# Local and strided attention: the masks are added by VectorE in PSUM, not by TensorE products

## The chip, the cores and the metric

One NeuronCore of one Trainium2 chip runs the kernel. The metric is the device time of one execution in microseconds (us).

## What is computed

Three layers follow each other for a batch of 4, with 576 tokens each. The change is in the first, attention with 8 heads of 64 over 576 positions:

```python
scores = scale * np.matmul(q, k.transpose(0, 1, 3, 2))
rel = pos[:, None] - pos[None, :]
mask_local = (rel >= 0) & (rel < stride)                                   # stride = 32
mask_strided = (rel >= 0) & (pos[None, :] % stride == pos[:, None] % stride)
masks = np.stack([mask_local if h < H // 2 else mask_strided for h in range(H)], axis=0)
scores = np.where(masks[None, :, :, :], scores, -1000000000.0)
attn = softmax(scores); out = attn @ v
```

Heads 0 to 3 look back over 32 positions, heads 4 to 7 at every 32nd earlier position. The second layer turns x = out (576 x 512) by the angle theta = x @ w_theta, mixes tokens with two 576 x 576 matrices and channels with w_ch. The third is a gated attention of 4 experts with causal masks, of which each token takes two. The output is 4 x 576 x 512 in float32.

## The kernel before

All engines follow one list of steps, written out by hand: a prologue (the first attention layer of batch 0 and the preparation of all weights), three rounds (in each, the channel mix and third layer of batch r-1 beside the first attention layer of batch r, then the token mix of batch r), and an epilogue. Each engine goes through the same list and emits its own part of each step, so the order on each engine is fixed, and semaphores connect the engines. A round is called by its number r from 1 to 3 here.

**First attention layer.** It runs by pairs of heads, p = 0 to 3: pairs 0 and 1 are local, 2 and 3 strided. A local head is cut into 6 blocks of 96 queries, each against up to 128 keys (block 0: 96 keys, as in lines 1183 to 1186). A strided head is reordered so that positions with the same remainder stand together: 18 positions in each of 32 groups, 7 groups (126 positions) to a block, 5 blocks, the last with 72. The scores of one head lie in one `wide` buffer of PSUM (two banks, 128 columns to a block). There are two `wide` buffers, one for each head of the pair, two `turned` buffers of one bank and two `acc` buffers of one bank.

The steps of a pair, and their lines:

- `prep` and `tail`: TensorE turns the raw q and k of the *next* pair into `turned` (lines 1152, 1161); ScalarE and VectorE copy them to `qt` and `kt` in SBUF (lines 736, 883, 888, 889).
- `scores`: TensorE first writes the mask into both `wide` buffers, as a product of a bf16 identity and the bf16 mask (line 1174: three products for each local head of 128, 384 and 256 columns, two for each strided one of 512 and 128). It then waits until `qt` and `kt` are copied, and adds the products of q and k on top of the masks (line 1189).
- `max`: VectorE takes the negative row maximum of each block (line 900); `exp`: ScalarE takes the exponential and its row sum out of `wide`, block by block (line 757). `norm`: VectorE makes the reciprocal (lines 916, 919) and scales head 0 (line 925); POOL scales head 1 (line 689).
- `turn`: TensorE turns the probabilities of the pair *behind* into `turned` (line 1230); ScalarE copies the first half of each to `pt` (line 772), VectorE the second (line 948).
- `values`: TensorE multiplies with v into both `turned` buffers (line 1260), VectorE copies the result to `xt` (line 961). `xu`: ScalarE and POOL split it (lines 783, 704).

**The order of a pair's slot** (function `attention_steps`), where "ahead" is the pair whose scores are made and "behind" the one before it: turn(behind, head 0), scores(ahead), max(ahead, 0), turn(behind, 1), max(ahead, 1), exp(ahead, 0), filling work, values(behind), prep(next pair), norm(ahead, 0), filling work, tail(next), exp(ahead, 1), filling work, norm(ahead, 1), xu(behind), filling work. For VectorE this makes the order: copy `pt`, maximum, copy `pt`, maximum, eviction of the first filling work, copies to `xt`, copy of `kt`, norm. TensorE's `prep` needs both `turned` buffers, and so the two copies to `xt`. The filling work is the rest of the three layers: `channel` (line 1040 on VectorE), `qk`, `v`, and in the prologue the turning of the token matrices (`wtok`, lines 1389, 863, 1108) and warming products (line 1396). In a round, pair 0 begins behind `channel(0)` and its own `tail`, pair 3 is followed by `rank` and `gate` (lines 1076 to 1095, small dependent operations on VectorE) and by the third layer's first unit.

The two causal masks of the third layer are added in the same way (line 1215); the change does not touch them.

## Time and profile before

| | |
|---|---|
| median of 3 runs | 632.44 us (630.7 to 634.88) |
| time of the profiled execution | 630.41 us |
| its span in the profile | 628.6 us |
| busy: TensorE / VectorE / ScalarE / POOL | 89% / 57% / 41% / 20% |
| mean granted TensorE clock | 0.973 of 2.4 GHz |

The span runs from the first to the last recorded instruction; 1.8 us of the execution's time lie around it. The profile's engines are PE (TensorE's products), PEld (its weight loads), DVE (VectorE), ACT (ScalarE), POOL (GpSimd) and SP (SyncE). L900 is line 900 of the kernel. In a timeline a row is one instruction or a few equal ones in a row (xN) with the start, the time from the first start to the last end, and in brackets the idle time before it with what ended it. Instructions on one engine overlap a little: the next can start while the last one is still being finished. float32 products of TensorE are recorded twice each (x24 are 12 products).

### The profile page before, as it was taken

What the parts mean: (1) busy time and instruction counts of PE and PEld (TensorE: products, weight loads), DVE (VectorE), ACT (ScalarE), POOL (GpSimd) and SP (SyncE); (2) the same over time, 40 slices, a digit from 0 to 9 for tenths busy, and PEclk for the clock granted to TensorE, in tenths of its full rate; (3) what the DMA queues carried; (4) which work ended last, traced back from release to release, by engine and by line L of the source; (5) the groups of instructions that cost most, each with busy time, mean ns of one, the idle gap of its engine ahead of it and who ended that gap; (6) DMA issues with size and microseconds to landing.
All of it is one profiled execution on the core that took longest, in us unless ns stands there. A gap on an engine that the chain in (4) does not pass through costs nothing.

```text
span 628.6 us, 11634 instructions
## 1 busy us (share of the span) xinstructions
PE 561.1 (89%) x4469; PEld 474.6 (75%) x4469; DVE 355.3 (57%) x835; ACT 260.8 (41%) x768; POOL 125.1 (20%) x128
## 2 busy tenths in 40 slices
PE   6776999999988989999988989999988889999777
PEld 4555679998865679998865679998856669998545
DVE  1466384666778641566778641575776832344462
ACT  1556263365442362365442362255533353112343
POOL 2012162001321142001321133001221215000110
PEclk9878999999999999999999989999989999999989
DMA  6900315321000012321000012330000010000002
GB/s 158 276 22 19 101 34 124 89 58 26 14 2 1 18 59 59 90 54 26 14 1 2 18 59 50 83 69 22 18 2 1 5 70 3 1 2 1 1 0 76
DMA packets 73413, 27.13 MB, mean 43 GB/s; under 512 B 68624, under 2 KB 68624, under 8 KB 73360
## 3 DMA queue, kind: packets, MB, share of 16 engines
q1 hardware_dynamic: 70992, 22.70, 14.5%
q10 hardware_dynamic: 2368, 3.70, 1.7%
q8 instruction: 36, 0.59, 0.4%
q14 instruction: 17, 0.14, 0.1%
HBM read 21.67 MB, written 4.72 MB: 42 GB/s over the span
## 4 chain that ended last, share of the span: by engine, by line
PE 72%; DVE 14%; ACT 6%; issue 4%; POOL 1%; ACTq 1%; DVEq 0%; POOLq 0%
PE acc L1126 34%; PE wide L1126 14%; PE wide L1210 4%; PE turned L1286 4%; PE wide L1189 3%; PE turned L1243 3%; PE turned L1230 3%; DVE xt L961 2%; PE turned L1152 2%; PE acc L1396 2%; ACT probs L757 2%; PE turned L1260 2%; PE wide L1174 1%; DVE probs L935 1%; DVE turns L983 1%
## 5 line engine op out<-in xcount | busy, mean ns | idle before, releaser
L689 POOL TENSOR_TENSOR probs<-probs,rec 96x768 f32<-96x768 f32 (+1 forms) x16 | 21.7, 1355 | 231.5 <-DVE rec L919 231.5
L764 ACT ACTIVATE probs<-wide,nmax 128x128 f32<-128x128 f32 (+4 forms) x72 | 39.1, 549 | 67.3 <-DVE nmax L904 64.9
L757 ACT ACTIVATE probs<-wide,nmax 96x128 f32<-96x128 f32 (+1 forms) x176 | 61.5, 370 | 10.3 <-issue 6.7
L772 ACT ACTIVATE pt<-turned 128x384 f32<-128x384 f32 (+3 forms) x64 | 30.9, 483 | 83.3 <-PE turned L1230 43.7
L698 POOL TENSOR_TENSOR probs<-probs,weight 128x128 f32<-128x128 f32 (+4 forms) x36 | 27.0, 769 | 167.4 <-DVE weight L942 167.4
L1126 PE MATMUL wide<-w_tok_hi,z_hi 128*128 128x288 f32 x216 | 46.8, 297 | 2.7 <-ACT o_sb L790 1.3
L948 DVE COPY pt<-turned 128x288 f32<-128x288 f32 (+4 forms) x72 | 32.0, 454 | 27.2 <-PE turned L1243 25.2
L1126 PE MATMUL wide<-w_tok_lo,z_hi 128*128 128x288 f32 x216 | 45.8, 293 | 0.0
L1126 PE MATMUL wide<-w_tok_hi,z_lo 128*128 128x288 f32 x216 | 45.8, 293 | 0.0
L711 POOL TENSOR_TENSOR z_lo<-absf,z_hi 128x512 fp32r<-128x512 f32 x20 | 28.3, 1415 | 70.2 <-ACT z_hi L820 70.2
L904 DVE TENSOR_REDUCE nmax<-wide 128x1 f32<-128x128 f32 (+4 forms) x72 | 32.7, 510 | 16.1 <-PE wide L1215 16.1
L1126 PE MATMUL acc<-xu_hi,w_ch_hi 128*128 128x288 f32 x128 | 39.2, 306 | 2.0 <-DVE xu_lo L1031 2.0
L1286 PE MATMUL turned<-pt,v 128*64 128x128 f32 (+2 forms) x480 | 28.8, 264 | 13.2 <-issue 7.3
L995 DVE TENSOR_TENSOR absf<-turned,absf 128x512 f32<-128x512 f32 (+1 forms) x20 | 13.7, 686 | 46.9 <-PE turned L1324 24.6
L1243 PE MATMUL turned<-ident,probs 128*128 128x128 f32 (+1 forms) x200 | 30.6, 282 | 10.1 <-DVE probs L935 6.6
L1126 PE MATMUL acc<-x_hi,w_qk_hi 128*128 128x288 f32 x128 | 39.5, 309 | 0.0
L1286 PEld LDWEIGHTS turned<-pt,v 128*64 128x64 f32 (+1 forms) x480 | 23.9, 138 | 19.0 <-issue 10.6
L1126 PE MATMUL acc<-x_hi,w_qk_lo 128*128 128x288 f32 x128 | 37.7, 295 | 0.0
L1126 PE MATMUL acc<-xu_hi,w_ch_lo 128*128 128x288 f32 x128 | 37.7, 295 | 0.0
L1126 PE MATMUL acc<-x_lo,w_qk_hi 128*128 128x288 f32 x128 | 37.7, 294 | 0.0
L1126 PE MATMUL acc<-xu_lo,w_ch_hi 128*128 128x288 f32 x128 | 37.7, 294 | 0.0
L757 ACT ACTIVATION_READ_ACCUMULATOR probs<-wide,nmax 96x1 f32 (+1 forms) x176 | 37.0, 210 | 0.0
(170 smaller groups left out, 1491.2 us busy)
## 6 DMA issues: line engine op xcount, KB each, us to landing
raw_q<-in_q SPq DMA_DIRECT2D x32, 128.0 KB, 2.4
raw_k<-in_k SPq DMA_DIRECT2D x32, 128.0 KB, 2.4
out<-o_sb SPq DMA_DIRECT2D x16, 256.0 KB, 2.0
raw_v<-in_v SPq DMA_DIRECT2D x64, 31.5 KB
raw_v<-in_v SPq DMA_DIRECT2D x16, 120.0 KB
raw_r<-in_moe_w_tok_r ACTq DMA_DIRECT2D x1, 1152.0 KB, 9.0
stage<-in_moe_w_theta ACTq DMA_DIRECT2D x2, 512.0 KB, 5.5
raw_i<-in_moe_w_tok_i ACTq DMA_DIRECT2D x1, 1024.0 KB, 10.9
```

The costliest lines, as they stand in the source:

```text
L689: g.tensor_tensor(pr, pr, rec[0:rows, 1, 0:nt].unsqueeze(2).broadcast_to([rows, nt, w]), ALU.mult).then_inc(s["probs_pool"], 1)
L698: ins = g.tensor_tensor(pr, pr, weight[:, j:j + 1].broadcast_to([P, n]), ALU.mult)
L711: g.tensor_tensor(z[1][:, chunk, :], src[:, m, :], z[0][:, chunk, :].bitcast(F32), ALU.subtract).then_inc(s["zl"], 1)
L757: e = a.activation(probs[0:rows, hh, t * P:t * P + w], wide[slot][0:rows, t * P:t * P + w], ACT.Exp, bias=nmax[0:rows, hh, t:t + 1], accum ...
L764: e = a.activation(probs[:, hh, to0:to0 + n], wide[slot][:, at0:at0 + n], ACT.Exp, bias=nmax[:, hh, j:j + 1], accum_out=sums[:, hh, j:j + 1])
L772: ins = a.activation(dst, src, ACT.Copy)
L904: ins = v_.tensor_reduce(nmax[:, hh, j:j + 1], wide[u[0]][:, at0:at0 + TOK[m][1] + TOK[m][2]], AX.X, ALU.max, negate=True)
L948: ins = v_.tensor_copy(dst, src)
L1126: ins = mm(place, lhs[x], rhs[y](cols), start=first and n == 0, stop=last and n == 2)
L1210: mm(wide[slot][k * rows:(k + 1) * rows, at0 + a0:at0 + a1], q3[hd, pair, t0:t0 + rows], k3[hd, pair, a0:a1], start=True, stop=True)
L1243: ins = nc.tensor.transpose(turned[slot][0:k, x:x + P], probs[:, hh, at0:at0 + k], ident[:, :])
L1286: ins = mm(turned[slot][hh * HD:(hh + 1) * HD, to:to + rows], v3[0:n, j, e * HD:(e + 1) * HD], pt[0:n, hh, x:x + rows], start=j == 0, stop ...
```

## The change

TensorE no longer makes the mask products of line 1174. The products of q and k write the scores alone (each starts its own group), and the first local block now takes 128 keys in place of 96, the last strided block 126 positions in place of 72, so that every column that is read later has been written. For that `qt` and `kt` are 54 columns longer (630), and VectorE sets these to zero once in each batch, in the tail of pair 2. At the beginning of `max`, VectorE adds the mask to the scores, from PSUM to the same place in PSUM: for a local head two additions (block 0 of 128 columns, then blocks 1 to 5 of 640), for a strided head one of 630 columns. It then waits for its own last addition by a new semaphore, `masked`, and takes the maximum as before. The masks in SBUF stay as they were (bf16).

```diff
--- before.py
+++ after.py
@@ -32,6 +32,7 @@
 SQ = R_T * R_N
 S_T = (STRIDE + R_T - 1) // R_T
 S_LAST = S - SQ * (S_T - 1)
+S_PAD = SQ * S_T
 
 MASKED = -1.0e30
 SCALE = 0.125
@@ -251,7 +252,7 @@
         p = step[2]
         return {f"qk_loaded{p % 2}": 16 * qk_dmas(p)}
     if k == "max":
-        return {"negmax": 1}
+        return {"negmax": 1, "masked": 1} if step[1] == "s1" else {"negmax": 1}
     if k == "norm":
         return {"den": 1, "recip": 1, ("probs_dve", "probs_pool")[step[4]]: 1}             | ({"weight": 1} if step[1] == "s3" and step[4] else {})
     if k == "values" and step[1] == "s1":
...
-            qt = sb("qt", [P, S], F32, zone)
-            kt = sb("kt", [P, S], F32, zone)
+
+            qt = sb("qt", [P, S_PAD], F32, zone)
+            kt = sb("kt", [P, S_PAD], F32, zone)
...
@@ -393,7 +395,7 @@
 
         full = {k: [sem(f"{k}_full{i}") for i in range(2)] for k in PLACES}
         read = {k: [sem(f"{k}_read{i}") for i in range(2)] for k in PLACES}
-        names = ["qk_loaded0", "qk_loaded1", "v_loaded0", "v_loaded1", "negmax", "den", "recip",
+        names = ["qk_loaded0", "qk_loaded1", "v_loaded0", "v_loaded1", "negmax", "masked", "den", "recip",
                  "probs_dve", "probs_pool", "weight", "xh", "xl",
                  "kf", "sin", "absf", "cos", "zc", "zh", "zl", "uh", "ul", "x2h", "x2l", "gate", "gate_exp",
                  "at_hi", "at_lo", "stored0", "stored1", "piece_hi", "piece_lo", "wt_hi",
@@ -489,7 +491,7 @@
             n = src.shape[1]
             if local(p):
                 return t[:, first:first + n], src
-            places = t[:, :].rearrange("p (r j) -> p r j", j=R_N)[:, :, first // STRIDE:(first + n) // STRIDE]
+            places = t[:, 0:S].rearrange("p (r j) -> p r j", j=R_N)[:, :, first // STRIDE:(first + n) // STRIDE]
             return places, src.rearrange("p (j r) -> p r j", r=STRIDE)
 
         def xt_columns(p, part):
@@ -885,6 +887,9 @@
                 elif kind == "tail":
                     wait_full(dve, "turned", uses[0])
                     tail = turned[uses[0][0]]
+                    if step[2] == PAIRS // 2:
+                        v_.memset(qt[:, S:S_PAD], 0.0)
+                        v_.memset(kt[:, S:S_PAD], 0.0)
                     v_.tensor_scalar(*turned_qk(qt, tail[:, 0:TAIL], step[2], NB), SCALE, None, ALU.mult)
                     v_.tensor_copy(*turned_qk(kt, tail[:, P:P + TAIL], step[2], NB))\
                         .then_inc(read["turned"][uses[0][0]], 1)
@@ -897,6 +902,15 @@
                     if step[1] == "s1":
                         rows, nt, w = tiles(step[2])
                         src = wide[u[0]][0:rows, 0:nt * P].rearrange("p (t n) -> p t n", n=P)[:, :, 0:w]
+                        if local(step[2]):
+                            v_.tensor_tensor(src[:, 0, :], src[:, 0, :], mask_l[0:rows, 0, :], ALU.add)
+                            parts = src[:, 1:nt, :]
+                            mask = mask_l[0:rows, 1, 0:w]
+                        else:
+                            parts, mask = src, mask_s[0:rows, 0:w]
+                        v_.tensor_tensor(parts, parts, mask.unsqueeze(1).broadcast_to(list(parts.shape)), ALU.add)\
+                            .then_inc(s["masked"], 1)
+                        dve.wait_ge(s["masked"], c.at("masked", 1))
                         v_.tensor_reduce(nmax[0:rows, hh, 0:nt], src, AX.X, ALU.max, negate=True)\
                             .then_inc(s["negmax"], 1)
                     else:
@@ -1166,28 +1180,19 @@
                     p = step[2]
                     rows, nt, w = tiles(p)
                     slots = [free("wide", hh) for hh in range(2)]
-                    for slot in slots:
-
-
-                        for ta, tb in ((0, 1), (1, 4), (4, nt)) if local(p) else ((0, 4), (4, nt)):
-                            mask = mask_l[0:rows, min(ta, 1), :] if local(p) else mask_s[0:rows, :]
-                            mm(wide[slot][0:rows, ta * P:tb * P], ident_b[0:rows, 0:rows],
-                               mask.unsqueeze(1).broadcast_to([rows, tb - ta, P]),
-                               start=ta % 4 == 0, stop=True, skip_group_check=True)
-
                     for u in note["prep"]:
                         pe.wait_ge(read["turned"][u[0]], u[1])
                     for t in range(nt):
                         if local(p):
                             n = LQ
-                            k0, k1 = (0, LQ) if t == 0 else (LQ * t - STRIDE, LQ * t + LQ)
+                            k0, k1 = (0, P) if t == 0 else (LQ * t - STRIDE, LQ * t + LQ)
                         else:
-                            n = SQ if t < nt - 1 else S_LAST
+                            n = SQ
                             k0, k1 = SQ * t, SQ * t + n
                         for hh, slot in enumerate(slots):
                             hd = slice(hh * D, (hh + 1) * D)
                             ins = mm(wide[slot][0:n, t * P:t * P + k1 - k0], qt[hd, rows * t:rows * t + n],
-                                     kt[hd, k0:k1], start=False, stop=True, skip_group_check=True)
+                                     kt[hd, k0:k1], start=True, stop=True)
                             if t == nt - 1:
                                 ins.then_inc(full["wide"][slot], 1)
                 elif kind == "scores":
```

## Rows read from the trace of the kernel before

**Rows 1.** The page: busy time of TensorE, and the chain that ended last, by engine.
```profile
PE 561.1 (89%) x4469; PEld 474.6 (75%) x4469; DVE 355.3 (57%) x835; ACT 260.8 (41%) x768; POOL 125.1 (20%) x128
...
PE 72%; DVE 14%; ACT 6%; issue 4%; POOL 1%; ACTq 1%; DVEq 0%; POOLq 0%
```

**Rows 2.** Timeline, TensorE, round 1, pair 1: start us, us, instruction, idle before.
```profile
135.93 0.82 PE L1174 MATMUL wide<-mask_l,ident_b 96*96 96x128 bf16 x6
136.68 1.50 PE L1189 MATMUL wide<-kt,qt 64*96 64x96 f32 x24
...
141.83 0.63 PE L1152 MATMUL turned<-ident,raw_q 128*128 128x128 f32 x4 [0.23 <-DVE xt L961]
```

**Rows 3.** Timeline, TensorE, round 1, behind pair 3.
```profile
173.11 0.43 PE L1230 MATMUL turned<-ident,probs 126*126 126x126 f32 x2 [1.04 <-DVE pt L948]
```

**Rows 4.** Timeline, VectorE, round 1, pair 1.
```profile
137.62 0.44 DVE L948 COPY pt<-turned 128x288 f32<-128x288 f32 x1
138.22 0.95 DVE L900 TENSOR_REDUCE nmax<-wide 96x6 f32<-96x768 f32 x1 [0.16 <-PE wide L1189]
139.09 0.44 DVE L948 COPY pt<-turned 128x288 f32<-128x288 f32 x1
...
141.23 0.88 DVE L961 COPY xt<-turned 128x288 f32<-128x288 f32 x2 [0.83 <-PE turned L1260]
```

**Rows 5.** Timeline, VectorE, round 1, pair 2.
```profile
150.40 0.82 DVE L900 TENSOR_REDUCE nmax<-wide 126x5 f32<-126x630 f32 x1 [1.29 <-PE wide L1189]
...
152.53 0.42 DVE L1059 COPY v<-acc 128x256 f32<-128x256 f32 x1 [0.23 <-PE acc L1126]
...
153.25 0.88 DVE L961 COPY xt<-turned 128x288 f32<-128x288 f32 x2 [0.23 <-PE turned L1260]
```

**Rows 6.** Timeline, TensorE, round 1, pair 2.
```profile
148.45 0.71 PE L1174 MATMUL wide<-mask_s,ident_b 126*126 126x512 bf16 x4
149.09 1.27 PE L1189 MATMUL wide<-kt,qt 64*126 64x126 f32 x20
```

**Rows 7.** Timeline, TensorE, round 1, pair 0.
```profile
123.03 1.50 PE L1189 MATMUL wide<-kt,qt 64*96 64x96 f32 x24
...
128.54 0.38 PE L1126 MATMUL acc<-xu_hi,w_ch_hi 128*128 128x288 f32 x1
```

**Rows 8.** Timeline, VectorE, round 1, pair 0.
```profile
122.59 0.21 DVE L889 COPY kt<-turned 128x64 f32<-128x64 f32 x1
...
124.56 1.82 DVE L900 TENSOR_REDUCE nmax<-wide 96x6 f32<-96x768 f32 x2 [0.45 <-PE wide L1189]
126.37 0.46 DVE L1040 SCALAR_TENSOR_TENSOR xt<-acc,xt 128x288 f32<-128x288 f32 x1
```

**Rows 9.** Groups of instructions, shapes apart: busy us, mean ns, idle before, releaser.
```profile
L1028 DVE TENSOR_TENSOR xt<-wide,xt 128x576 f32<-128x576 f32 x4 | 3.0, 758 | 16.1 <-PE wide L1126 16.1
...
L1017 DVE TENSOR_TENSOR xt<-acc,xt 128x288 f32<-128x288 f32 x8 | 3.3, 448 | 0.0
```

**Rows 10.** Timeline, VectorE, round 1: an instruction that waits for the one before.
```profile
129.43 0.16 DVE L916 TENSOR_SCALAR den<-sums 96x6 f32<-96x6 f32 x1
129.62 0.19 DVE L919 RECIPROCAL rec<-den 96x6 f32<-96x6 f32 x1
```

**Rows 11.** Timeline, VectorE, round 1, behind pair 3.
```profile
165.04 1.22 DVE L961 COPY xt<-turned 128x378 f32<-128x378 f32 x2 [0.39 <-PE turned L1260]
```

**Rows 12.** Timeline, VectorE, prologue, pairs 1 and 3.
```profile
27.85 0.95 DVE L900 TENSOR_REDUCE nmax<-wide 96x6 f32<-96x768 f32 x1 [1.32 <-PE wide L1189]
...
53.63 0.82 DVE L900 TENSOR_REDUCE nmax<-wide 126x5 f32<-126x630 f32 x1 [0.54 <-PE wide L1189]
```

**Rows 13.** Line 1093's instructions: duration ns min/median/max, first and last start.
```profile
L1093 DVE TENSOR_TENSOR gate<-gate,grec x4: 179/1106/1109, 171.1 to 575.3; 128x20 f32<-128x20 f32 x4
```

**Rows 14.** Timeline, all engines, prologue: VectorE and POOL side by side.
```profile
51.27 1.24 POOL L689 TENSOR_TENSOR probs<-probs,rec 126x630 f32<-126x630 f32 x1 [8.34 <-DVE rec L919]
...
51.94 0.82 DVE L1108 TENSOR_TENSOR w_tok_lo<-acc,w_tok_hi 128x512 fp32r<-128x512 f32 x2 [0.82 <-ACT w_tok_hi L863]
```

More of the change, by code:

```diff
@@ L352, in program @@
         with ExitStack() as zone:
-            sb("before_probs", [P, 2 * (2 * NT + L_T) * 2 * D + 2 * S], F32, zone)
+            sb("before_probs", [P, 2 * (2 * NT + L_T) * 2 * D + 2 * S_PAD], F32, zone)
             stage += [sb(f"stage{2 + i}", [P, STAGE_W], F32, zone) for i in range(STAGE_N)]
@@ L358, in program @@
             absf = sb("absf", [P, NT, DM], F32, zone)
-        sb("zone_a", [P, 2 * (2 * NT + L_T) * 2 * D + 2 * S + 4 * L_T * P])
+        sb("zone_a", [P, 2 * (2 * NT + L_T) * 2 * D + 2 * S_PAD + 4 * L_T * P])
         o_sb = sb("o_sb", [P, 2, DM])
```

## The prediction

> **What bounds the kernel now.** I read the page first: TensorE is busy for 89% of the span and holds 72% of the chain that ended last, VectorE 14% of it [rows 1]. An instruction taken from TensorE can therefore count in full, and one given to VectorE costs nothing as long as VectorE has idle time before the next thing that TensorE needs from it. Whether it has cannot be read from VectorE's 57% average; it must be read in the timeline of a pair's slot, and there from the brackets, which say who waits for whom. In a round the slot of each pair has one such meeting point. For pairs 1 and 2 it is `prep`: TensorE starts it 0.23 us late, waiting for VectorE's copy to `xt` [rows 2]. Behind pair 3 it is the `turn` of the next unit, which waits 1.04 us for VectorE's copy of `pt` [rows 3]. VectorE's own idle time ahead of these points is small: 0.16 + 0.83 us in pair 1 [rows 4], 1.29 + 0.23 + 0.23 in pair 2 [rows 5]. The three rounds repeat each other within a few hundredths, so I work out round 1 and take it three times.
>
> **What is removed.** The mask products hold TensorE from 135.93 to 136.68, 0.75 us, in a local pair [rows 2], and from 148.45 to 149.09, 0.64 us, in a strided one [rows 6]. The padding gives a little back. A local pair's score products take about 1.44 us (the 1.50 us of the row less the overlap at its end) for 736 columns of each head, 1.96 ns a column, so 32 more columns cost 0.06 us; a strided pair's take 1.21 us for 576, so 54 more cost 0.11 us [rows 2, 6]. Net 0.69 and 0.53 us. Pair 0 of a round is an exception. Its scores start at 123.03 [rows 7], and the copies of its own tail end only at 122.59 + 0.21 = 122.80 [rows 8]. In pair 1 the work on TensorE began 0.16 us after the copy that it waited for (141.23 + 0.44, half of the 0.88 for two copies, to 141.83) [rows 2, 4]. So without masks the scores could start at about 122.96: the mask products were hidden there, and pair 0 gains nothing.
>
> **What is added on VectorE.** No row shows VectorE writing into PSUM. The nearest rows are additions that read PSUM and SBUF and write SBUF: 758 ns for 576 columns, 448 for 288 [rows 9], 1.076 ns a column and 138 ns fixed. That gives 0.276 us for 128 columns, 0.816 for 630, 0.827 for 640. An independent instruction starts 0.08 us before the one ahead ends (138.22 + 0.95 against 139.09) [rows 4]; a dependent one starts 0.03 after it (129.43 + 0.16 against 129.62) [rows 10]. A local head's maximum is thus put off by 0.276 - 0.08 + 0.827 + 0.03 = 1.05 us, a strided head's by 0.816 + 0.03 = 0.85. Both heads of 16 pairs: 30 us more of VectorE. As bounds I take the columns alone, with nothing fixed (0.83 and 0.68 us), and the columns twice, should reading and writing the same bank take turns (1.88 and 1.53). I use the middle figures, since the rows that they come from differ from the new instruction only in the place of the result.
>
> The fixed part may be charged too low. The rows above say 138 ns. The Trainium skill ("Perfetto Trace Analysis", section "Optimizing Scalar/DVE Operations") puts VectorE's overhead on PSUM at about 125 ns of engine time and the recorded latency at about twice that; by its 250 ns each waited-for addition would be 0.11 us dearer, and the sum for 24 of them in the rounds 2.6 us higher.
>
> **Pair 1 (local).** Behind the addition are queued, on VectorE: maximum 0, copy of `pt`, additions and maximum 1, and the copies to `xt`, for which `prep` on TensorE waits. VectorE has copied `pt` by 138.06, so it can begin with the masks at 137.98, although the scores are there 0.69 us earlier. Then: maximum 0 at 139.03, copy of `pt` at 139.90 (+0.87), the second mask at 140.26, maximum 1 at 141.31, copy to `xt` at 142.18, with the lengths of [rows 4]. That is 0.95 us later than 141.23, and `prep` follows it: TensorE loses 0.95 us where it should have gained 0.69. The `values` products before it are barely touched (the copy of `pt` ends at 140.34, about when they would start anyway).
>
> **Pair 2 (strided).** The scores end 0.53 us earlier, so the mask starts at 149.87 in place of the maximum at 150.40 [rows 5]. Maximum 0 at 150.72, copy of `pt` at 151.46, mask 151.82, maximum 1 at 152.67, eviction of v at 153.40, the gate logits, and the copy to `xt` 0.41 us after v's eviction (153.25 - 0.23 idle - 0.08 overlap - 152.53), at 153.81: 0.56 us later than before.
>
> **Pair 3 (strided).** The same pattern without a `prep`, with 0.39 us idle before the copy to `xt` [rows 11] in place of 0.23: 0.16 less, 0.4 us late. From there VectorE works without a gap through `norm`, `rank` and `gate`, and TensorE waits for it at 173.11 [rows 3], so 0.4 us late there too, and TensorE's earlier gain only lengthens its wait.
>
> **Pair 0 (local).** Scores end 0.06 us later. Mask at 124.62, maxima at 125.67 and 127.59, so the eviction of channel(1, 0) moves from 126.37 to 128.46 and ends at 128.92 [rows 8]. TensorE wanted this `acc` buffer at 128.54 [rows 7]; it gets it at 128.92 + 0.16 = 129.08, 0.5 us late. This is a new wait.
>
> **Elsewhere.** In the prologue pair 1's maximum started at 27.85 and pair 3's at 53.63 because of the scores [rows 12], and both lead on to `exp` and the token matrices. Less 0.69 and plus 1.05 is 0.4 for pair 1; for pair 3, less 0.53 and plus 0.85 is 0.3. Pair 0 stands under ScalarE's issue of DMAs and pair 2 under POOL's part of `norm`: nothing. The two memsets in the tail of pair 2 are 54 columns each; as copies of 64 columns take 0.21 us [rows 8], they cost 0.3 us or less, ahead of a longer idle time of VectorE. No DMA is moved. The epilogue has no such pairs.
>
> **The sum.** A round: 0.5 + 0.95 + 0.56 + 0.4 = 2.4 us; three rounds 7.2, the prologue 0.7, together 7.9 us on the profiled execution's 630.41: 638.3. That execution was 2.0 us faster than the median of the runs shown, 632.44; against the median I expect 640.3. With the low price (0.22 us less for each local head, 0.17 for each strided one) the rounds lose 4.7 us less and the prologue 0.4: plus 2.8, 635.2.
>
> **Rivals.**
> - *The masks come off TensorE's path and VectorE has room (faster).* It decides at `prep` of pair 1: of the 2.10 us that the two additions take there 0.95 arrive at TensorE, so they would have to take at most 1.15 us, 0.58 a head, for no loss, and about 0.46 us, 0.23 a head, for the full gain. Then a round gains 0.69 + 0.53 + 0.53 = 1.75 us, the three 5.3 and the prologue 0.6: 626.5. For it speaks the 57% of VectorE; against it every price above, 1.05 us a head. 0.10.
> - *Part of the delay is absorbed.* The price nears the low bound, or a later idle time of TensorE takes it up, as the 1.04 us behind pair 3 would if VectorE's chain there had slack: 633 to 637. Against it: the rows behind pair 3 show none. 0.20.
> - *The additions wait for POOL.* One small addition of VectorE takes 1,106 ns in most cases and 179 in the best [rows 13]. If that is POOL's doing, and the masks of pairs 2 and 3 met it once each, it would be 0.93 us each, 5.6 us in the rounds: 646. Against it: an addition with one input in PSUM ran 0.82 us for 512 + 64 columns beside a running POOL instruction, no longer than its columns ask [rows 14]. 0.06.
> - *The columns count twice in PSUM.* 0.83 us more a local head, 0.68 a strided one: 6.0 us a round, 18 in three and about 1.5 in the prologue: 660. 0.04.
>
> **Chances and range.** The forecast's own case (637 to 644) has 0.60. About 1% (6.3 us) is what a measurement of this kernel can tell from no change, that is 626.1 and 638.8. Of the 0.60, 0.10 lies below 638.8. Slower: 0.50 + 0.06 + 0.04 = 0.60. Within 1%: 0.10 + 0.20 + 0.04 of the first rival = 0.34. Faster: 0.06. The range of 633 to 647 holds the forecast, the absorbed delay and the wait for POOL, and leaves out the gain and the double columns, 0.14, and some 0.05 at the edges.
>
> **What would show it.** In the changed kernel's timeline: additions of about 0.28 and 0.83 us (local) and 0.82 us (strided); the copy to `xt` with no idle time before it in pairs 1 and 2; TensorE's wait before `prep` up from 0.23 to about 1.8 us in pair 1 (0.23 + 0.69 + 0.95, less what `values` starts late); a new wait for channel(1, 0) in pair 0; the wait at the `turn` behind pair 3 near 2 us. VectorE's busy time goes up by 30 us and TensorE's down. I am wrong if `prep` of pair 1 doesn't wait longer than before, or if the additions are under 0.6 us a head.

## The result, and the profile after

| | before | after |
|---|---|---|
| median (4 runs each, in turn) | 632.79 us (630.7 to 634.88) | 645.5 us (645.04 to 645.74) |
| profiled execution, its span | 630.41, 628.6 us | 645.04, 643.1 us |
| mean granted TensorE clock | 0.973 | 0.966 |

The change makes the kernel slower: ratio 1.0205 (95% interval 1.0169 to 1.0241), 12.7 us at the medians. Forecast were 7.9 us. The measured 645.5 us lies in the forecast's range of 633 to 647, and above the 637 to 644 of its own case. Executions of one kernel differ by up to about 1.5% with the clock that they are granted, and those that were slower still are left out of every ratio here.

In the changed kernel the lines have moved: 1189 is 1194 (scores), 900 is 914 (maximum), 948 is 962 (copy of `pt`), 961 is 975 (copy to `xt`), 1152 is 1166 (`prep`), 1230 is 1235 (`turn`), 1126 is 1140, 1040 is 1054; the additions are 906 and 911. The page of after, where [rows 1] stood: the busy times, and the chain by engine.

```profile
PE 560.4 (87%) x4389; PEld 474.2 (74%) x4389; DVE 382.2 (59%) x891; ACT 260.8 (41%) x768; POOL 124.9 (19%) x128
...
PE 63%; DVE 22%; ACT 6%; issue 5%; POOL 1%; ACTq 1%; DMA 1%; DVEq 0%; POOLq 0%
```

TensorE lost 80 products and 0.7 us of busy time, VectorE gained 26.9 us (382.2 - 355.3). Its average went only from 57% to 59%, but its part of the chain from 14% to 22%.

The price of the additions, after, all instructions of lines 906 and 911 (duration in ns min/median/max, first and last start in us, shape):

```profile
L906 DVE TENSOR_TENSOR wide<-wide,mask_l x16: 281/285/296, 15.0 to 439.6; 96x128 f32<-96x128 f32 x16
...
L911 DVE TENSOR_TENSOR wide<-wide,mask_l x16: 815/819/819, 15.2 to 439.8; 96x640 f32<-96x640 f32 x16
L911 DVE TENSOR_TENSOR wide<-wide,mask_s x16: 808/812/823, 43.4 to 464.4; 126x630 f32<-126x630 f32 x16
```

They were priced at 276, 827 and 816 ns. Writing the result into PSUM costs no more than writing it to SBUF [rows 9].

VectorE of after, round 1, pair 1, where [rows 4] stood (start us, us, instruction, idle before with what ended it):

```profile
143.50 0.45 DVE L962 COPY pt<-turned 128x288 f32<-128x288 f32 x1
143.87 0.28 DVE L906 TENSOR_TENSOR wide<-wide,mask_l 96x128 f32<-96x128 f32 x1
144.07 0.81 DVE L911 TENSOR_TENSOR wide<-wide,mask_l 96x640 f32<-96x640 f32 x1
144.92 0.95 DVE L914 TENSOR_REDUCE nmax<-wide 96x6 f32<-96x768 f32 x1
145.79 0.44 DVE L962 COPY pt<-turned 128x288 f32<-128x288 f32 x1
...
148.08 0.81 DVE L975 COPY xt<-turned 128x288 f32<-128x288 f32 x2
```

The maximum of head 0 starts 1.05 us after the first addition (144.92 - 143.87), and the copy to `xt` has no idle time before it, where it had 0.83; in pair 2 it has none either. From 906 of head 0 to the copy to `xt` it is 4.21 us (143.87 to 148.08), where the prediction worked out 4.20 (137.98 to 142.18). TensorE of after, the same stretch, and `prep` of pair 2 and the `turn` behind pair 3 [rows 2, 3, 6]:

```profile
143.40 1.07 PE L1235 MATMUL turned<-ident,probs 96*128 96x96 f32 x6
...
146.38 1.21 PE L1265 MATMUL turned<-pt,raw_v 96*64 96x96 f32 x24 [0.29 <-DVE pt L962]
148.67 0.63 PE L1166 MATMUL turned<-ident,raw_q 128*128 128x128 f32 x4 [1.08 <-DVE xt L975]
...
161.31 0.63 PE L1166 MATMUL turned<-ident,raw_q 128*128 128x128 f32 x4 [1.13 <-DVE xt L975]
...
180.95 0.44 PE L1235 MATMUL turned<-ident,probs 126*126 126x126 f32 x2 [1.62 <-DVE pt L962]
```

The waits before the two `prep` went from 0.23 to 1.08 and 1.13 us, the one behind pair 3 from 1.04 to 1.62. Pair 0 has its new wait: after its `prep`, line 1166 at 133.70, the products of channel(1, 0) start at 134.40, 0.70 us later and right behind the eviction of their buffer; before it was 0.35 (128.19 to 128.54).

The whole round can be measured from landmarks that both kernels have: the start of the `prep` made in pair 0, 1 and 2, and VectorE's first copy to `gate_last` behind pair 3 (line 1094, now 1108). The view by stretches, before (stretch, its us, busy us and instructions of PE, PEld, DVE, ACT and POOL, granted clock, share of DMA, GB/s), for pair 0's last part with channel(0), pair 1, pair 2, pair 3, and at the end a fixed stretch of the prologue:

```profile
127.75:141.83 14.08, 13.86 (x138) 12.88 (x137) 10.04 (x22) 7.82 (x31) 1.47 (x1) 1.00 0.22 51
141.83:153.86 12.03, 11.80 (x119) 10.90 (x119) 7.17 (x19) 6.34 (x27) 2.84 (x2) 1.00 0.11 26
153.86:172.26 18.40, 18.21 (x162) 15.75 (x162) 13.43 (x40) 9.33 (x40) 5.21 (x4) 1.00 0.08 18
10.00:75.00 65.00, 49.78 (x371) 36.90 (x370) 34.14 (x77) 30.83 (x115) 10.90 (x8) 0.87 0.39 109
```

The same, after:

```profile
133.27:148.67 15.40, 13.80 (x132) 12.52 (x131) 12.81 (x28) 8.70 (x37) 1.47 (x1) 1.00 0.17 39
148.67:161.31 12.64, 11.40 (x114) 10.61 (x115) 8.64 (x23) 6.32 (x27) 2.83 (x2) 1.00 0.11 26
161.31:180.10 18.79, 17.95 (x158) 15.41 (x158) 14.83 (x42) 9.82 (x40) 5.20 (x4) 1.00 0.07 17
10.00:75.00 65.00, 47.67 (x337) 36.22 (x336) 40.78 (x90) 31.00 (x115) 9.75 (x8) 0.79 0.33 96
```

(The stretch ahead of these, into pair 0, is 10.46 us in both.) A round loses 1.32 + 0.61 + 0.39 = 2.32 us, at full clock in both kernels; the other two rounds show the same lengths within 0.05 us. That is 7.0 us in three rounds.

The rest is outside them, in several places. The prologue, from the first `prep` on TensorE to the first theta eviction on VectorE, takes 64.0 us before and 68.3 after, at a granted clock of 0.79 in place of 0.87 (the stretch of 65 us above). The first `prep` starts at 10.33 us before and 11.17 after; over all kernels here that start lies between 10.3 and 11.8, so the 0.8 us belong to the execution. And the end of each token mix is slower with the same products. TensorE over its last 144 records, up to the `prep` of round 2, before and after (stretch, its us, busy us and records, granted clock, DMA):

```profile
240.29:258.76 18.47, 18.47 (x144) 1.00 0.47 106
248.16:267.09 18.93, 18.93 (x144) 1.00 0.46 103
```

TensorE is busy throughout, at full clock, and takes 2.5% longer. From one of VectorE's reads of `wide` there to the next (lines 1012 and 1028 before) it is 8.59 us before and 8.80 after, in all four token mixes of each. Every experiment below has the longer time too, e1 as well, which makes no additions, but for e6, which is as before, and e2, which has it in two of its four. The cause stays open. A whole token mix is 0.4 to 0.5 us longer where both kernels ran it at full clock, which makes some 1.9 us in the four (an estimate).

Between the landmarks of a round and the next, the records of all kernels also hold short stretches at the lower clock, which come and go from one execution to the next: from behind pair 3 to the next round it is 86.3 and 87.9 us before, at clock 1.00 and 0.98, and 86.8 and 91.7 after, at 1.00 and 0.96. So two single profiles can differ by several us there, and only landmarks at full clock, or medians, are compared below.

The experiments ask three things: whether the rounds' terms are what the prediction says they are, what the mask products cost on TensorE, and what the additions of the prologue cost. In what follows, a "round" is given as its three lengths: before 14.08 / 12.03 / 18.40, after 15.40 / 12.64 / 18.79.

### The profile page after: what moved, and what is told of

Read it like the earlier page. It is cut to its first block, busy times and chain, and to the rows that moved or that the text cites. A ratio compares the mean times of both kernels' runs of the same rounds, so it can differ in the third digit from the quotient of the medians.

```text
span 643.1 us, 11530 instructions
## 1 busy us (share of the span) xinstructions
PE 560.4 (87%) x4389; PEld 474.2 (74%) x4389; DVE 382.2 (59%) x891; ACT 260.8 (41%) x768; POOL 124.9 (19%) x128
## 3 DMA queue, kind: packets, MB, share of 16 engines
q1 hardware_dynamic: 70992, 22.70, 14.3%
## 4 chain that ended last, share of the span: by engine, by line
PE 63%; DVE 22%; ACT 6%; issue 5%; POOL 1%; ACTq 1%; DMA 1%; DVEq 0%; POOLq 0%
PE acc L1140 29%; PE wide L1140 14%; PE wide L1215 4%; PE turned L1291 4%; DVE wide L911 3%; PE turned L1248 3%; PE wide L1194 3%; DVE nmax L914 2%; DVE xt L975 2%; PE acc L1401 2%; PE turned L1166 2%; PE turned L1235 1%; ACT probs L759 1%; DVE probs L949 1%; DVE pt L962 1%
## 5 line engine op out<-in xcount | busy, mean ns | idle before, releaser
L766 ACT ACTIVATE probs<-wide,nmax 128x128 f32<-128x128 f32 (+4 forms) x72 | 39.0, 548 | 68.3 <-DVE nmax L918 62.6
L774 ACT ACTIVATE pt<-turned 128x384 f32<-128x384 f32 (+3 forms) x64 | 30.8, 482 | 76.9 <-PE turned L1248 39.1
L700 POOL TENSOR_TENSOR probs<-probs,weight 128x128 f32<-128x128 f32 (+4 forms) x36 | 26.9, 767 | 166.7 <-DVE weight L956 166.7
L1140 PEld LDWEIGHTS wide<-w_tok_hi,z_hi 128*128 128x128 f32 x216 | 34.4, 189 | 5.3 <-issue 5.3
L1291 PEld LDWEIGHTS turned<-pt,v 128*64 128x64 f32 (+1 forms) x480 | 24.2, 139 | 18.9 <-issue 10.3
```

What stands on the lines that cost most here:

```text
L700: ins = g.tensor_tensor(pr, pr, weight[:, j:j + 1].broadcast_to([P, n]), ALU.mult)
L766: e = a.activation(probs[:, hh, to0:to0 + n], wide[slot][:, at0:at0 + n], ACT.Exp, bias=nmax[:, hh, j:j + 1], accum_out=sums[:, hh, j:j + 1])
L774: ins = a.activation(dst, src, ACT.Copy)
L1140: ins = mm(place, lhs[x], rhs[y](cols), start=first and n == 0, stop=last and n == 2)
L1291: ins = mm(turned[slot][hh * HD:(hh + 1) * HD, to:to + rows], v3[0:n, j, e * HD:(e + 1) * HD], pt[0:n, hh, x:x + rows], start=j == 0, stop ...
```

## Experiments: one half of the change without the other

**e1, no masks at all** (line 1174 gone, and no additions; the masks of the first layer are left out of the computation). After, less:

```diff
-                        if local(step[2]):
-                            v_.tensor_tensor(src[:, 0, :], src[:, 0, :], mask_l[0:rows, 0, :], ALU.add)
...
-                        dve.wait_ge(s["masked"], c.at("masked", 1))
                         v_.tensor_reduce(nmax[0:rows, hh, 0:nt], src, AX.X, ALU.max, negate=True)\
```

> The changed kernel without the additions: the scores of the first attention layer get no mask at all (left out). Theory A, late VectorE: without the additions VectorE has its old idle time, and the missing mask products count where they are not hidden: 5.3 us less than before in the three rounds and about 0.6 in the prologue, 626 to 628 us. Theory B, the clock: the missing products let TensorE fall to 1.2 GHz in the prologue and that costs some 4 us whatever VectorE does: 630 to 632 us, with more of the prologue at half clock than before.

Measured: 631.47 us (12 runs), ratio 0.9999 (0.9968 to 1.003): no gain. The round is 13.85 / 11.56 / 17.91: pair 1 gains 0.23 and not 0.69, pair 2 0.47, pair 3 0.49. The timeline of VectorE in e1, round 1, pair 1, shows why:

```profile
136.14 0.46 DVE L1045 SCALAR_TENSOR_TENSOR xt<-acc,xt 128x288 f32<-128x288 f32 x1 [0.83 <-PE acc L1131]
136.51 1.69 DVE L1052 TENSOR_TENSOR x_lo<-xt,x_hi 128x576 fp32r<-128x576 f32 x2
138.13 0.45 DVE L953 COPY pt<-turned 128x288 f32<-128x288 f32 x1
```

And TensorE of e1 in the same stretch:

```profile
136.53 1.55 PE L1185 MATMUL wide<-kt,qt 64*96 64x128 f32 x24
138.01 1.08 PE L1226 MATMUL turned<-ident,probs 96*128 96x96 f32 x6
```

TensorE is ahead by the missing products, but its next `turn` takes 1.08 us for six products that took 0.66 right before: it waits between them for VectorE's copy of `pt`, and that stands behind two splits of `x_lo` on VectorE. The gain is lost in a wait that is inside a group and has no bracket. The mask products were in good part hidden in pair 1 too. By the landmarks the three rounds are 3.6 us shorter; the medians have 1.1 us, and their interval ends at 2.0. Two things take the rest back: the slower token mixes (1.9 us), and a lower clock, 0.967 on average over e1's runs where before has 0.974 (the table further down). Even masks at no cost would not have paid measurably.

**e2, both** (before, with VectorE's additions as in the change and TensorE's products kept; the mask is added twice). To before are added the lines 905 to 913 of the change's `max` and their semaphore, nothing else.

> The kernel before, with the additions on VectorE beside the mask products (the masks are added twice). Theory A: VectorE's delays are all there and TensorE gains nothing: from the rows, 0.5 us in pair 0, 1.2 in pair 1, 1.1 in pair 2, 0.9 in pair 3, 3.7 a round, 11 in three, and 2 to 3 in the prologue: 645 to 648 us, at or above the changed kernel. Theory B: TensorE keeps its work and its clock in the prologue; only the rounds are slower: about 640 us.

Measured: 646.82 us (6 runs), 1.0223 (1.0179 to 1.0268); the round is 15.68 / 13.08 / 19.28. Beside after's 645.5 the products cost 1.3 us in all here, within the intervals of each other. By the landmarks their removal gives back 0.28 + 0.44 + 0.49 = 1.2 us a round, as much as in e1 (0.23 + 0.47 + 0.49). So the additions cost 3.5 us a round (1.60 + 1.05 + 0.88), and the removed products give a third of it back. The prologue, with TensorE's mask products in it, has the clock at 0.76 and is 69.9 us long; e1's, without products and additions, has 0.89 and 63.5 us. So it isn't the missing products that lower the clock there.

## Experiments: rounds and prologue apart

For these the choice is made by round r and pair p (r = 0 is the prologue's batch); where it says no, masks are made as before (`keep_products` says no everywhere; the two memsets stay):

```diff
+def by_vector(r, p):
+    return r == 0
...
+                        if by_vector(r, step[2]):
+                            if local(step[2]):
...
+                    for slot in slots if not by_vector(r, p) or keep_products(r, p) else ():
```

**e3, the prologue only** (`r == 0`).

> Additions on VectorE in the prologue (batch 0) alone, mask products in the three rounds as before. Theory A with the profile of the changed kernel (its prologue is 5.5 us longer, 0.8 of it a late first load): 637 to 638 us. If the prologue's loss is chance in one profiled execution: 633 to 634 us, as the prediction had it (0.7).

Measured: 638.34 us (9 runs), 1.0091 (1.0059 to 1.0122), 5.7 us slower (3.7 to 7.7), the token mixes' 1.9 us among them. The rounds are those of before. In its profile, 6.1 us longer than before's, the prologue has only 1.5 of them (65.5 us at 0.82); the first `prep` is 1.4 us late, and behind round 1, where the code is that of before, there are 3.5 more, at clock 0.96 in place of 1.00 (the token mix's 0.5 is among them).

**e4, the rounds only** (`r > 0`).

> Additions on VectorE in the three rounds alone, mask products in the prologue as before. Theory A: 2.4 us a round, 7 in three: 639 to 641 us. If contention or a lower clock in the rounds cost something of its own: 643 us or more.

Measured: 642.91 us (6 runs), 1.0154 (1.0113 to 1.0194), 10.3 us at the medians and 7.1 to 12.3 by the interval; the round is 15.41 / 12.63 / 18.82, which is after's, and 7.0 us in three. The rest isn't in the rounds: the token mixes have 1.9 us, and the prologue of the profiled execution, whose code is that of before but for the two memsets, took 67.0 us at clock 0.84. The same prologue in e8 and e9 below took 64.7 and 62.1 us, at 0.89 both. So its length differs by 5 us from one execution to the next, and one profile isn't enough to judge it; medians are.

**e11 and e12** divide the prologue: pairs 0 and 2 (`r == 0 and p in (0, 2)`), for which the prediction had nothing, and pairs 1 and 3, for which it had 0.7 us.

> VectorE's additions in pairs 0 and 2 of the prologue alone, where the prediction let them cost nothing. If that is right: as before, 631.5 to 633.5 us, and the whole loss of the prologue (5.7 us in e3) belongs to pairs 1 and 3. If the prologue is lost to TensorE's clock whatever pair is late: 635 to 637 us, with more of it at half clock.

> VectorE's additions in pairs 1 and 3 of the prologue alone, the other half of e3. The prediction's terms for these pairs (0.4 and 0.3 us): 633 to 634 us. If the delays are these but bring more time at TensorE's half clock with them, as the difference between e3 (5.7 us) and e11 (1.8 us) suggests: 635.5 to 637.5 us, with more of the prologue at half clock than before.

Measured: e11 633.48 us (12 runs), 1.0028 (1.0 to 1.0055), 1.8 us, which is hardly clear of none; e12 636.03 (12 runs) against 631.22 on its chip, 1.008 (1.0052 to 1.0108), 5.0 us. The prediction had the right pairs, and too small a size (0.7 us). By stretches, the same 65 us of the prologue in e12:

```profile
10.00:75.00 65.00, 49.43 (x346) 36.57 (x345) 37.26 (x84) 30.94 (x115) 9.56 (x8) 0.79 0.34 96
```

In this profile the clock is at 0.79 with the additions of only two pairs. e11 and e12 together make 6.8 us, e3 5.7 for all four pairs, no further apart than their intervals. Both e11 and e12 have the slower token mixes, of some 1.9 us, and so has e3. That is all of e11's 1.8 us: pairs 0 and 2 cost nothing that can be told, as the prediction had it. It leaves about 3.1 us for pairs 1 and 3 and 3.8 for all four (estimates). What a lower clock does to the pieces on the chain is seen at `prep` of pair 2. TensorE, prologue, before:

```profile
32.92 0.63 PE L1152 MATMUL turned<-ident,raw_q 128*128 128x128 f32 x4 [2.40 <-DVE xt L961]
...
41.71 1.19 PE L1230 MATMUL turned<-ident,probs 96*128 96x96 f32 x6 [0.43 <-POOL probs L689]
...
46.51 0.63 PE L1152 MATMUL turned<-ident,raw_q 128*128 128x128 f32 x4 [0.62 <-DVE xt L961]
```

TensorE, prologue, after:

```profile
34.02 1.09 PE L1166 MATMUL turned<-ident,raw_q 128*128 128x128 f32 x4 [2.39 <-DVE xt L975]
...
44.15 1.19 PE L1235 MATMUL turned<-ident,probs 96*128 96x96 f32 x6 [1.44 <-POOL probs L691]
...
48.95 1.09 PE L1166 MATMUL turned<-ident,raw_q 128*128 128x128 f32 x4 [0.34 <-DVE xt L975]
```

The same four transposes take 0.63 us at 2.4 GHz and 1.09 at 1.2 GHz, twice over, and each time the next step of the chain stands behind them. The idle time of TensorE before the `turn` at 44.15 grew by 1.0 us; it waits there for `norm`, which comes behind VectorE's additions.

How much of a kernel's time goes with its clock can be asked of all runs, as each has its mean granted clock beside its time. In 67 executions of the kernel before, taken beside the experiments, the time rises by 3.9 us for each 0.01 that the clock is lower, and scatters by 1.1 us around that line. The last column is an estimate from it: what a kernel takes more than before takes at the same clock, with its 95% interval.

| | mean, above before's 631.8 us | mean clock (before 0.974) | above before at the same clock |
|---|---|---|---|
| e1, no masks | 0.3 | 0.967 | -2.4 (-3.4 to -1.4) |
| e11, prologue 0 and 2 | 2.0 | 0.970 | 0.7 (0.2 to 1.2) |
| e12, prologue 1 and 3 | 4.3 | 0.965 | 1.1 (0.4 to 1.8) |
| e3, the prologue | 6.4 | 0.960 | 1.1 (0.3 to 2.0) |
| e4, the rounds | 10.9 | 0.969 | 9.2 (8.5 to 10.0) |
| after | 13.6 | 0.963 | 9.4 (7.6 to 11.0) |

The rounds' loss is there at the same clock: 7.0 us and the token mixes' 1.9. Of e3's 6.4 us 5.3 go with the clock, as much as before itself loses in an execution with that clock. The 1.1 that are left are no more than the token mixes' 1.9, so at the same clock the prologue's additions cost nothing that can be told. This is an association: four of e3's nine clocks lie a little below the lowest of the 67, and what lowers the clock was not isolated. But a longer kernel alone does not do it, as e4 shows.

## Experiments: single steps of a round

**e8 and e9**, one run each: only pair 1 of the rounds by VectorE (`r > 0 and p == 1`), only pair 0 (`r > 0 and p == 0`).

> VectorE's additions in pair 1 of the three rounds alone, everything else as before. To be read from the profile: prep of pair 1 to prep of pair 2, 14.08 us before and 15.40 with the whole change. The prediction's step for pair 1 was 0.95 us, which gives 15.03; the missing 0.37 would then be pair 0's wait for channel(1, 0). If pair 1 costs all of it: 15.40.

> VectorE's additions in pair 0 of the three rounds alone. From prep of pair 1 to prep of pair 2, 14.08 us before: about 14.45 if TensorE waits for the acc buffer of channel(1, 0), as the prediction's step for pair 0 says (0.5 us); with 15.06 for pair 1 alone that would complete the 15.40 of the whole change. 14.08 if it does not wait.

Measured (635.92 and 634.74 us, one profiled run each): from `prep` to `prep` e8 takes 15.06 us in place of 14.08, so 0.98; e9 14.45, so 0.37, with the other lengths as before. Together 1.35, and the change has 1.32: the two steps add up. TensorE of e8, `prep` of pair 1:

```profile
145.16 0.63 PE L1176 MATMUL turned<-ident,raw_q 128*128 128x128 f32 x4 [1.07 <-DVE xt L985]
```

The 1.08 us of after is there with pair 1 alone.

**e10, the large additions twice** (the second of 640 or 630 columns again, so that the mask is added twice there):

```diff
                         dve.wait_ge(s["masked"], c.at("masked", 1))
+                        v_.tensor_tensor(parts, parts, mask.unsqueeze(1).broadcast_to(list(parts.shape)), ALU.add)\
+                            .then_inc(s["masked"], 1)
+                        dve.wait_ge(s["masked"], c.at("masked", 2))
```

> The changed kernel with the long addition of each head (640 or 630 columns) made twice, 0.85 us more of VectorE a head. Theory A says that no idle time of VectorE is left ahead of the meeting points, so all of it arrives: prep of pair 1 to prep of pair 2 from 15.40 to 18.8 us (1.7 of pair 1, 1.7 of pair 0 by channel(1, 0)), to prep of pair 3 from 12.64 to 14.3, behind pair 3 from 18.8 to 20.5; 6.8 us a round, 20 in three, and 3 to 6 in the prologue: 668 to 672 us. If TensorE's lower clock or another engine made up the loss, less than half of it: under 656 us.

Measured: 677.9 us (4 runs), 1.0708 (1.0643 to 1.0773), 32.4 us above after (677.9 - 645.5; expected were 668 to 672). The 32 added instructions put their maxima off by 0.83 + 0.03 us each, 27.5 us in all, so the kernel lost 5 us more than VectorE was given: nothing that VectorE is given finds a free place any more. Round 2 is 18.88 / 15.87 / 21.97, where 18.8, 14.3 and 20.5 were expected. The first holds; the other two are longer with the clock at 0.90 and 0.92 in them, where after has 1.00. The prologue is at clock 0.68 and 73.7 us:

```profile
10.00:75.00 65.00, 47.52 (x307) 36.83 (x306) 46.03 (x96) 30.48 (x114) 9.51 (x7) 0.68 0.36 96
```

The granted clock of the same stretch over the kernels that change the prologue is 0.87, 0.84, 0.82, 0.79, 0.79 and 0.68 (before, e11, e3, e12, after, e10), and the prologue's length 64.0, 64.6, 65.5, 67.9, 68.3 and 73.7 us. These are single profiles, and before's own prologue spans 62.1 to 67.0 us at 0.84 to 0.89 (e4, e8, e9); only the last three lie beyond that.

## Experiments: can the wait be put elsewhere?

The additions and the maximum of head 1 stand before the copies to `xt` on VectorE, for which `prep` waits. **e5** moves them behind, in pairs 0 to 2; **e6** does the same to before.

```diff
+        later = bool(nxt) and nxt[0] == "s1"
         if ahead:
-            steps += [("max",) + ahead + (1,), ("exp",) + ahead + (0,)]
+            steps += ([] if later else [("max",) + ahead + (1,)]) + [("exp",) + ahead + (0,)]
...
             steps.append(("prep",) + nxt)
+        if ahead and later:
+            steps.append(("max",) + ahead + (1,))
```

> The changed kernel with one step moved: in the slots of pairs 0 to 2 the mask and maximum of head 1 come behind the copies to xt and the copy of kt, not ahead of them. Theory A (what costs is VectorE's work ahead of the copies that TensorE waits for, and the prologue's low clock follows from these waits): from prep of pair 1 to prep of pair 2 goes back from 15.4 to about 14.3 us, to prep of pair 3 from 12.6 to about 11.7; pair 3's part stays 0.4 us late; the prologue loses most of its 5 us; 634 to 637 us. Theory C (the additions cost by their mere number, VectorE is the bound): no better than the changed kernel, 644 to 646 us.

> The kernel before with the same step moved, as the control of e5. Theory A: only the 0.23 us waits before prep go, some 0.5 us a round: 630.5 to 632.5 us, no change that can be told. If the late maximum delays exp of head 1 and the turns behind it: over 634 us.

Measured: e5 649.66 us (4 runs), 1.0271 (1.0233 to 1.031), slower than after; e6 633.88 (10 runs), 1.0025 (0.9996 to 1.0054). In e5 pair 2 is back at 11.73 us, as was hoped, pair 1 only at 15.16 (hoped for were 14.3), and the delay comes back in two other places: behind pair 3 (19.67 us in place of 18.79), and in pair 0, where the eviction of an `acc` buffer now stands behind the additions. TensorE of e5, round 1, pair 0:

```profile
141.48 0.40 PE L1143 MATMUL acc<-xu_hi,w_ch_hi 128*128 128x288 f32 x1 [0.91 <-DVE xt L1057]
```

The three lengths of e5 add up to 46.56 us, and after's to 46.83. So the 4 us by which e5 is slower than after are not in the rounds. In the two profiles they are in the prologue (71.0 us in place of 68.3) and in the epilogue, behind the last `gate_last` (53.5 us in place of 49.7); why was not traced.

In e6 the lengths 14.08 / 12.03 / 18.40 are unchanged although VectorE now has less to do before the copies to `xt`. VectorE of e6, round 1, pair 1:

```profile
144.53 0.88 DVE L964 COPY xt<-turned 128x288 f32<-128x288 f32 x2 [1.69 <-PE turned L1263]
```

It is idle for 1.69 us in place of 0.83 before the copies, and TensorE still waits 0.23 us for them. So the 0.23 us before `prep` [rows 2] was never VectorE being late: it is the way from the last `values` product to the copy and back.

**e7** takes what looked best: pair 2 alone by VectorE, with the later maximum everywhere (`r > 0 and p == 2`).

> The kernel before with the step moved, and VectorE's additions in pair 2 of the three rounds alone, where TensorE's mask products are not hidden and VectorE has the most idle time. Theory A: to prep of pair 3 goes from 12.03 to about 11.65 us, with pair 1 at 13.85: 0.6 us a round less than before, 630 to 632 us. Theory C: 0.5 us or more above e6 a round.

Measured: 638.08 us (7 runs), 1.0081 (1.0048 to 1.0114). Pair 2 takes 11.72 us, 0.31 less than before, and pair 3 19.24, 0.84 more. TensorE of e7 behind `prep` of pair 2:

```profile
161.57 0.39 PE L1153 MATMUL acc<-w_vg_hi,x_hi 128*128 128x260 f32 x1 [0.58 <-DVE logit L1087]
```

TensorE waits there for v's eviction, which stands behind the addition. A round is 0.53 us longer than e6's, 1.6 in three, of the 4.2 us between the medians of e7 and e6; the token mixes have another 1.9. No version that was run is faster than the kernel before.

## Why the prediction came out right, and where it was off

- **The prices.** 0.276, 0.827 and 0.816 us were forecast, 0.285, 0.819 and 0.812 measured; a local maximum starts 1.05 us after its first addition, as worked out. The additions' durations add up to 30.8 us, and the forecast had 30; VectorE's busy time rose by 26.9, as instructions on it overlap a little and the page counts such time once.
- **The fixed part, by rule and by row.** The trace has 281 to 296 ns for 128 columns, which leaves no room for 250 ns beside them: at 1.076 ns a column, 0.138 us are columns. The rule of the Trainium skill ("Perfetto Trace Analysis", section "Optimizing Scalar/DVE Operations"), as the prediction read it, would have made it about 0.39 us; the trace does not agree. Counted from one start to the next, the first addition holds VectorE for less still, 0.20 us (143.87 to 144.07).
- **Pair 1, 0.95 us:** measured 0.98 alone (e8). **Pair 0, 0.5:** 0.37 (e9), the wait being the one that was named. **Pair 2, 0.56:** 0.61. **Behind pair 3, 0.4:** 0.39. A round 2.32 against 2.4, three 7.0 against 7.2. TensorE's wait before `prep` of pair 1 was to be near 1.8 us and is 1.08; the rest stands in the `turn` (1.07 us where 0.66 is normal) and before `values` (0.29), so the sum is right and its place was not. Behind pair 3 the wait was to be near 2 us and is 1.62, though the delay itself is right.
- **TensorE's saving.** The prediction counted it as hidden in pair 0 and lost in pair 1, and used it in pairs 2 and 3 to start VectorE 0.53 us earlier. By e2 against after the products' removal gives 0.28 us up to the `prep` made in pair 1, 0.44 to the next and 0.49 behind pair 3. The first rival took 0.69 + 0.53 + 0.53 us a round for VectorE at no cost; e1 has 0.23 + 0.47 + 0.49. Pair 1's part was too large there, because TensorE's next `turn` meets VectorE all the same.
- **The prologue, 0.7 us: this is the term that was mis-sized.** It measured 5.7 us alone (e3, 3.7 to 7.7), or some 3.8 without the token mixes. The step took each delay once, at the lengths that the rows of before show, and put a lower clock at nothing. At the same clock e3 is 1.1 us slower in all; 5.3 go with the lower clock, part of them behind the prologue.
- **A term that the sum did not have:** the token mixes, 1.9 us.
- **The sum, and luck.** 7.0 + 5.7 makes 12.7 us, the measured loss, but the 7.0 are read from landmarks and the 5.7 from medians, so it is no proof. By medians e3 and e4 add up to 16.0 us, with the token mixes in both, and so to 14.1 with them counted once; 12.7 lies within their intervals. With the terms apart it is 7.0 for the rounds, 1.9 for the token mixes and 3.8 for the prologue, of which only the first is well measured. The forecast's own case ended at 644 us. The measured 645.5 is inside the range because this was drawn up to 647 for the wait for POOL, which did not happen. So the rounds' mechanism was right, and that the total is in the range was in part luck.
- **The rivals.** Faster, and partly absorbed: in no landmark of after is a delay taken up; each of the four steps arrives at TensorE. The columns twice: excluded by 819 ns. The wait for POOL: excluded by the additions' spread of 15 ns, and directly by this pair of rows. POOL of after, round 1, pair 2:

```profile
155.83 1.41 POOL L706 TENSOR_TENSOR xu_lo<-xt,xu_hi 128x576 fp32r<-128x576 f32 x1
```

VectorE of after, the same time:

```profile
156.79 0.82 DVE L911 TENSOR_TENSOR wide<-wide,mask_s 126x630 f32<-126x630 f32 x1 [0.83 <-PE wide L1194]
157.64 0.82 DVE L914 TENSOR_REDUCE nmax<-wide 126x5 f32<-126x630 f32 x1
```

The addition runs 0.45 us beside POOL's and takes what it takes alone. The Trainium skill ("SBUF — State Buffer", section "Who interferes with whom") says that a VectorE instruction with at most one SBUF input, outside VectorE's two-port performance modes, does not contend with GpSimd; the trace agrees, with 0.82 us.

**What stays open.** That VectorE's delays in the prologue bring the lower clock is an association over these kernels: e3, e12 and e2 have it, while e4 and e6, whose prologues are before's but for two memsets or the order of one maximum, were granted 0.84 in one profile each. A kernel that keeps the clock up in these waits by other products was not tried. So the size of the part that goes with the clock is an estimate (5.3 of e3's 6.4 us), and its cause is not shown. Nor is it shown why the end of the token mixes is slower.

## What to carry to other kernels

Before an instruction is taken from the busiest engine, look for what that engine does right after it: if it then waits for the engine that is to take the work, the work was free where it stood, and is paid in full where it goes. An average of 57% says nothing about room; the few tenths of idle time before each meeting point do, and they gave 7.2 us where 7.0 were measured. Count a delay in a sparse stretch, where TensorE already waits and the clock already drops, as the uncertain one: it cost some 3.8 us here and not 0.7. And compare times at the same granted clock before a difference of 1% is explained.

## What the runs showed that was not expected

- Work that is moved behind one meeting point is paid at the next: 0.31 us gained in pair 2 came back as 0.84 behind pair 3 (e7), and the same move on the changed kernel left its rounds 0.3 us shorter each and the whole 4 us longer (e5, 649.66 against 645.5).
- A short idle time before a product need not be an engine that is late: the 0.23 us before `prep` did not move when VectorE had 0.95 us less before it and was idle for 1.69 us (e6).
- A wait can be inside a group of equal instructions and leave no bracket: six transposes that take 0.66 us took 1.07, the difference being a wait for a buffer (e1, and after at 143.40).
- Doubling the added work much more than doubled its price: the second set of large additions cost 32.4 us, the first with the small ones 12.7.
- The kernel before loses 3.9 us for each 0.01 of its mean granted clock. The rounds' loss is there at the same clock (e4, 9.2 us), most of the prologue's is not (e3, 1.1 of 6.4, token mixes included).
- The same 144 records of TensorE's products, back to back at full clock, took 18.93 us in place of 18.47 in a part that the change does not touch.
